# The order of the passes over high and low parts in the expert products of a two-layer mixture

## What was changed

In both products the passes with the high part on the left (over all pieces of the contraction, with high and then low weights) come first, and the passes with x_lo or h_lo follow after them. The wait for x_lo moves from the first piece to behind all high passes; the waits for the two halves of h_lo move to the low passes. Number, shapes and operands of the passes stay.

```diff
 first_product:
                         pe.wait_ge(w_ready, done + (k + 1))
-                        for x, w, first, last in ((x_hi, w_hi, True, False), (x_hi, w_lo, False, False),
-                                                  (x_lo, w_hi, False, True)):
-                            if k == 0 and last:
-                                pe.wait_ge(xlo_ready[m], j + 1)
+                        for w, first in ((w_hi, k == 0), (w_lo, False)):
                             for n in range(FF // 512):
-                                mm = pe.matmul(ps[:, H_BANK + n], x[:, k * P:(k + 1) * P],
-                                               w[:, cols_at(off, k * FF + n * 512)],
-                                               start=(k == 0 and first), stop=(k == KD - 1 and last))
+                                pe.matmul(ps[:, H_BANK + n], x_hi[:, k * P:(k + 1) * P],
+                                          w[:, cols_at(off, k * FF + n * 512)], start=first, stop=False)
+                    pe.wait_ge(xlo_ready[m], j + 1)
+                    for k in range(KD):
+                        for n in range(FF // 512):
+                            mm = pe.matmul(ps[:, H_BANK + n], x_lo[:, k * P:(k + 1) * P],
+                                           w_hi[:, cols_at(off, k * FF + n * 512)], start=False, stop=(k == KD - 1))
                     mm.then_inc(h_done[m], 1)
 second_product:
                             pe.wait_ge(hhi_ready[m], j * 2 + (f // 4 + 1))
-                            pe.wait_ge(hlo_ready[m], j * 2 + (f // 4 + 1))
                         if f * DM % CH == 0:
                             pe.wait_ge(w_ready, done + (CH1 + f * DM // CH + 1))
-                        for h, w, first, last in ((h_hi, w_hi, True, False), (h_hi, w_lo, False, False),
-                                                  (h_lo, w_hi, False, True)):
-                            mm = pe.matmul(ps[:, O_BANK], h[:, f * P:(f + 1) * P],
-                                           w[:, cols_at(off, KD * FF + f * DM)],
-                                           start=(f == 0 and first), stop=(f == KF - 1 and last))
+                        for w, first in ((w_hi, f == 0), (w_lo, False)):
+                            pe.matmul(ps[:, O_BANK], h_hi[:, f * P:(f + 1) * P],
+                                      w[:, cols_at(off, KD * FF + f * DM)], start=first, stop=False)
+                    for f in range(KF):
+                        if f % 4 == 0:
+                            pe.wait_ge(hlo_ready[m], j * 2 + (f // 4 + 1))
+                        mm = pe.matmul(ps[:, O_BANK], h_lo[:, f * P:(f + 1) * P],
+                                       w_hi[:, cols_at(off, KD * FF + f * DM)], start=False, stop=(f == KF - 1))
                     mm.then_inc(o_done[m], 1)
```

## The computation

```python
# _moe_ref (first mixture); _moe2_ref has another gate and the same two products
e_idx = np.argmax(logits, axis=1)
...
for e in range(E):                       # E = 8
    mask = e_idx == e
    h = np.maximum(x[mask] @ w1[e], 0.0) # 512 -> 1024
    out[mask] = gate_w[mask, None] * (h @ w2[e])   # 1024 -> 512
```

## The kernel as it stood

| | before |
|---|---|
| median of the runs | 916.44 us |
| profiled execution's own time | 916.0 us |
| its span in the trace | 914.2 us |
| mean granted TensorE clock | 0.97 |
| TensorE matmuls busy (PE) | 864.8 us, 95%, x5217 |
| TensorE weight loads busy (PEld) | 719.5 us, 79%, x5218 |
| GpSimd busy (POOL) | 474.1 us, 52% |
| VectorE busy (DVE) | 331.7 us, 36% |
| ScalarE busy (ACT) | 314.6 us, 34% |
| chain that ended last, share of PE | 38%: second product 17%, first product 17% |

### One profiled run, no edit

How to read it: one execution, slowest core, us unless ns; L and a number is a source line. 1 busy time by engine, 2 the same in 40 slices (tenths; PEclk the granted TensorE clock), 3 DMA queues, 4 the chain that set the end, 5 groups by cost and what they waited for, 6 DMA issues and landing times. The chain is left out here.

```text
span 914.2 us, 18666 instructions
## 1 busy us (share of the span) xinstructions
PE 864.8 (95%) x5217; PEld 719.5 (79%) x5218; DVE 331.7 (36%) x542; ACT 314.6 (34%) x558; POOL 474.1 (52%) x464
## 2 busy tenths in 40 slices
PE   8999988999999999999998669999999999999993
PEld 5899976888888888888887457888888888888872
DVE  4888867520000340000034780344400583343400
ACT  1222244333433433434333113343343343343340
POOL 5355545654444555444456324556545666656542
PEclk9999999999999999999999869999999999999996
DMA  8889981640110440110114042344411463333100
GB/s 300 305 238 272 219 265 40 230 138 23 46 46 15 138 125 27 46 38 31 43 64 130 23 153 82 106 143 139 124 46 38 136 205 119 129 119 128 44 12 23
DMA packets 34443, 103.96 MB, mean 114 GB/s; under 512 B 10362, under 2 KB 10522, under 8 KB 31856
## 3 DMA queue, kind: packets, MB, share of 16 engines
q1 hardware_dynamic: 17120, 71.47, 26.1%
q0 software_dynamic: 10096, 25.71, 8.4%
q10 hardware_dynamic: 7200, 6.41, 2.0%
HBM read 87.39 MB, written 20.89 MB: 118 GB/s over the span
## 5 line engine op out<-in xcount | busy, mean ns | idle before, releaser
L579 PE MATMUL ps<-w_all,h_hi 128*128 (+1 forms) x864 | 277.9, 403 | 6.9 <-POOL h_lo L930 6.3
L1371 DVE CAST w_all<-stage 128x1024 f32 (+1 forms) x80 | 74.8, 935 | 471.1 <-PE ps L555 390.5
L555 PE MATMUL ps<-w_all,x_hi 128*128 (+1 forms) x864 | 244.3, 405 | 1.0 <-ACT x_hi L733 0.9
L579 PEld LDWEIGHTS ps<-w_all,h_hi 128*128 128x128 f32 x864 | 160.3, 190 | 41.4 <-issue 7.8
L555 PEld LDWEIGHTS ps<-w_all,x_hi 128*128 128x128 f32 x864 | 160.9, 192 | 36.3 <-issue 2.4
L579 PE MATMUL ps<-w_all,h_lo 128*128 (+1 forms) x432 | 171.5, 397 | 0.0
L923 POOL TENSOR_TENSOR x_lo<-x_full,x_hi 128x512 fp32r<-128x512 f32 x57 | 77.8, 1364 | 157.3 <-ACT x_full L734 157.3
L930 POOL TENSOR_TENSOR h_lo<-h_full,h_hi 128x512 fp32r<-128x512 f32 x108 | 139.1, 1312 | 25.6 <-ACT h_hi L746 24.8
L555 PE MATMUL ps<-w_all,x_lo 128*128 (+1 forms) x432 | 136.6, 397 | 2.1 <-POOL x_lo L923 2.1
L1373 DVE TENSOR_TENSOR w_all<-stage,w_all 128x1024 f32 (+1 forms) x80 | 121.5, 1519 | 10.9 <-DVE w_all L1371 0.5
L738 ACT ACTIVATE h_sb<-ps 128x1024 f32<-128x1024 f32 x54 | 55.3, 1025 | 175.5 <-PE ps L555 175.5
(11 more groups left out here) (213 smaller groups left out, 870.2 us busy)
## 6 DMA issues: line engine op xcount, KB each, us to landing
stage<-weights SPq DMA_DIRECT2D x88, 512.0 KB, 4.1
qkv_sb<-qkv SPq DMA_DIRECT2D x20, 1024.0 KB, 7.6
x_rows<-x_sb ACTq DMA_DIRECT2D x24, 256.0 KB, 6.1
qkv_sb<-qkv SPq DMA_DIRECT2D x4, 768.0 KB, 6.6
decay_sb<-decay SPq DMA_DIRECT2D x1, 774.0 KB, 8.7
xg<-y_rows,gather_idx POOLq DMA_INDIRECT x31, 3.5
xg<-x_rows,gather_idx POOLq DMA_INDIRECT x29, 3.4
out<-y_sb,scatter_idx POOLq DMA_INDIRECT x28, 2.8
```

The costliest lines, as they stand in the source:

```text
L555: mm = pe.matmul(ps[:, H_BANK + n], x[:, k * P:(k + 1) * P], w[:, cols_at(off, k * FF + n * 512)], start=(k == 0 and first), stop=(k == KD ...
L579: mm = pe.matmul(ps[:, O_BANK], h[:, f * P:(f + 1) * P], w[:, cols_at(off, KD * FF + f * DM)], start=(f == 0 and first), stop=(f == KF - 1 ...
L1371: v.tensor_copy(w_hi[:, cols], raw).then_inc(whi_ready, 1)
```

## A guess before measuring

The prediction took TensorE to bound the kernel where the change acts. Its terms, 2.6 + 1.3 + 1 = 4.9 us of 916.4, gave likeliest 911.5 us, range 906.5 to 916.5.

## Timing with the edit

The edit saved 0.92% of the run time.

The changed kernel takes 908.51 us (median; 905.7 to 909.39) beside 916.96 us of the kernel before, run on the same chip. The ratio is 0.9908, with a 95% interval of 0.9886 to 0.9930: about 8.4 us, or 0.9%, faster.

The account below looks back on a forecast made before the run.

Parts of the forecast that it names:

- Inside the blocks the order was said not to matter: Inside the 54 blocks: same passes, weight loads and accumulators, so no difference expected from the order.
- The earlier start of the last blocks: Last block of each mixture: high passes start at h_hi, subtractions run beneath; about 1.3 us each, 2.6 us together.
- The slow passes: Behind the 3.09 us wait: some eight passes at about 0.43 instead of 0.23 us; 1 us counted over both ends.
- The wait for x_lo: A mixture's first block: the 2.1 us wait vanishes, the next gather may take part back; 1.3 us counted.
- The strongest way to the other side: First block of every expert: just-in-time weights cost up to 1.4 us per product, near 925 us; given little chance.

## Afterwards

### Why the prediction was right

The main cause of the measured gain is the last block of each of the two mixtures. There TensorE used to stand 3.1 to 3.2 us for h_lo and then, on the profiled run, made some eight of its 24 passes at half clock. With the high passes first it waits 1.1 to 1.5 us for h_hi and keeps the full clock. Those two blocks became 3.20 and 3.55 us shorter, 6.75 of the 7.9 us between the spans. With only the second product reordered the kernel took 909.46 us beside 916.57 us, 7.1 us less, and both last blocks had the length of the full change.

- **Inside the blocks the order was said not to matter.** That holds: the distance between blocks is 13.76 us before and after in the first mixture, 12.47 and 12.46 us in the second. With the new order kept but the waits for h_lo put back in front of it, the kernel took 914.54 us, near the 916.57 us of the kernel before.
- **The earlier start of the last blocks was counted at 2.6 us and measured 3.7.** The prediction took off each end one of the two subtractions that make h_lo, 1.27 us. At the second mixture's end h_hi was written at 890.20 us, but GpSimd was issuing a scatter until 891.08 us and began the subtraction only at 891.10 us. The wait for h_lo held this 0.9 us of queueing too, and the start came 2.0 us earlier (4.18 to 2.17 us behind the eviction ahead of it). At the first mixture's end GpSimd and VectorE worked at once, the two subtractions took 3.10 us, and the start came 1.65 us earlier.
- **The slow passes were counted at 1 us over both ends and cost 3.1 us.** The prediction read a loss of 1.6 us behind one such wait and counted only a part of it as won. In fact, behind the shorter waits the granted clock stayed at 1.00, and the 24 passes took 6.07 instead of 7.6 us at both ends. With the old order and 13 filler matmuls filling the wait, the passes took 6.06 and 6.07 us, and the kernel 913.25 us beside 916.57 us. So the shorter wait brings 3.7 us and the clock 3.1 us: of the two terms of the last blocks this second one was the most mis-sized, by a factor of three.
- **The wait for x_lo was counted at 1.3 us, and no gain from its going can be shown.** It vanished, but it was not in a mixture's first block: it stood in the first product of the second mixture's second block. With only the first product reordered the kernel took 916.0 us beside 916.57 us, ratio 0.9986 (0.9961 to 1.0011): from 3.6 us less to 1.0 us more, so 1.3 us is neither shown nor excluded. In the trace after the change TensorE came to the second block's rows as long behind the first mixture's last eviction as before (41.54 and 41.53 us), but the rows landed 1.9 us later, and the wait for them grew from 1.71 to 3.59 us. GpSimd's subtraction, copy and gather issue that bring these rows took 5.04 us there and 3.36 us before. They took 5.00 us with the old order and the fillers, and 3.37 us with only the first product reordered, which speaks against the order as the reason; why they went slower was not tried.
- **The strongest way to the other side, weights arriving too late for the longer tail, did not happen:** no wait of TensorE for weights appears in the list after the change. Its price was loose as well: up to 1.4 us in 16 loads is up to 22 us for one product of each, about 939 us, so the forecast's price of near 925 us does not follow from its terms.

The range held the time, and the direction was right. The sum of 4.9 us was short of the measured 8.4 us (7.9 us between the two spans), mostly by the two terms of the last blocks, 1.1 and 2.1 us too small. The 1.3 us counted for x_lo, for which nothing could be shown, made up a part of that by luck. Of the 7.9 us the 1.15 us outside the two last blocks stay open: 0.84 us of them lie in the stage of routing and first block, whose length varied from 58.69 to 60.51 us over six kernels without regard to the order.

### What to carry to other kernels

When operands of one accumulation become ready at different times, order the passes by readiness: here it cost nothing where TensorE was never idle (13.76 us a block both ways) and paid where the pipeline drains, at the last block of a loop. Look for such drains in the list of waits by count: here two waits in 54 blocks held 6.75 of the 7.9 us that were won. Price a TensorE wait with what follows it, since the passes behind it may run at half clock, and price it to the moment of the producer's release, with whatever stands ahead of the producer in its own queue.

### What the runs showed of the hardware

Behind a TensorE wait of 3.1 to 3.2 us the clock does not always fall. Six such waits were profiled: behind five of them passes started about 0.43 us apart for a while, and the passes to the eviction took 7.4 to 8.7 us; behind one, in the kernel with the new order and the waits in front, the clock stayed full and they took 6.08 us. The length alone does not decide: the wait that kept the clock was 3.10 us, and one that lost it 3.09 us. Behind the four waits of 1.1 to 1.6 us it never fell. The Trainium skill ("TensorE: Matmul & The Clock Gate", Part 1, What's actually happening) says of the change from half to full clock that its moment varies from run to run. These rows show a like scatter for the fall; what decides it no run here shows.

GpSimd and VectorE slow one another when both work at once. At the first mixture's end the kernel before shows, in its timeline:

```profile
492.50 0.69 DVE L1371 CAST w_all<-stage 128x1024 f32 x1
...
493.33 1.23 DVE L1373 TENSOR_TENSOR w_all<-stage,w_all 128x1024 f32 x1
...
494.27 3.10 POOL L930 TENSOR_TENSOR h_lo<-h_full,h_hi 128x512 fp32r<-128x512 f32 x2 [0.80 <-ACT h_hi L746]
494.47 1.76 DVE L1371 CAST w_all<-stage 128x1024 f32 x1
...
496.37 2.08 DVE L1373 TENSOR_TENSOR w_all<-stage,w_all 128x1024 f32 x1
...
497.33 2.26 POOL L923 TENSOR_TENSOR x_lo<-x_full,x_hi 128x512 fp32r<-128x512 f32 x1
```

The same pair of subtractions takes 2.50 us at the second mixture's end, where VectorE is idle; VectorE's subtraction takes 1.23 us where at most its last 0.3 us meet one of GpSimd's, and 2.08 us beside GpSimd; its cast takes 0.69 and 1.76 us. The rows read as if the two took turns: VectorE's subtraction of 2.08 us ends 1.08 us behind the end of GpSimd's pair (497.37 us), and GpSimd's next one (2.26 us) ends 1.14 us behind that; no run tried it. The Trainium skill ("GPSIMD Engine Reference", Specifications) says that GpSimd shares its interfaces to SBUF with VectorE and contends with VectorE instructions that have two SBUF inputs; the subtraction is one of those and agrees. The cast has one input; whether it runs in the two-port mode, which the page names as well, no run here shows.
